# ScalarE starts the first product of 88 slices of the first MoE block with a rank-one term

### What does this kernel compute?

```python
X = fft(fft(x, axis=1), axis=2).real                  # 2 x 3008 x 256
h = X.reshape(6016, 256) @ w_in                       # first block, 2048 hidden features
g = where(h > 0, h, exp(min(h, 0)) - 1)
y = g @ w_out
h = y @ moe2_w_in                                     # second block
out = (max(h, 0) + alpha * min(h, 0)) @ moe2_w_out
```

### What was edited?

For every slice with s >= 4 that is not the one behind a transform (t < 5 and f == FLIP_AT[t]), 88 slices by this rule, ScalarE writes P's bank before TensorE comes to it: UB (the 512-vector of the tile, broadcast over the partitions by a DMA) times v_sb (feature 128's weight for each hidden feature, a scalar per partition). It does so behind the exponential of slice s - 3, once combine(s - 2) has read the bank. TensorE then adds three matmuls onto that bank; the fourth stays in eight slices, and W1e shrinks to the five slices of features that need it. v_sb is made once, by 16 fp32 matmuls with one column (columns128) between up1(0, 1) and up1(0, 2), after all folds of the weights have been read out. The vector for UB is copied once more, in fp32, stored to DRAM and loaded per tile.

```diff
--- before.py
+++ after.py
@@ -47,6 +47,19 @@
 LATE_F = (FOLDS - LATE_FOLDS) * 2
 FOLD_AT = 5
 
+BARE = (0, 1, 2, FLIP_AT[0], FLIP_AT[1])
+
+
+def seeded(s):
+
+    t, f = s // NF, s % NF
+    return s >= 4 and not (t < LAST and f == FLIP_AT[t])
+
+
+def seeds_to(s):
+    return sum(seeded(i) for i in range(s + 1))
+
+
 LOADS = (0, "c47", 1, 2, 3, "w0", "cw", 4, 5, "w1", 6, 7, "cf", 8, 9, 10, 11, 12, "w2", 13, "w3", 14, 15)
 
 def program(nc, x, wa, wb, w2, w3_in, w4_in, alpha, c47, cw, cf, out):
@@ -56,6 +69,7 @@
     e_dram = nc.dram_tensor("e_scratch", [2, B * K2, N1], fp32).ap()
     y_dram = nc.dram_tensor("y_scratch", [NT, PT, YW], fp32).ap()
     w3_dram = nc.dram_tensor("w3_scratch", [PT, NP, NQ7, 2, PT], fp32).ap()
+    u_dram = nc.dram_tensor("u_scratch", [B * K2, N1], fp32).ap()
     w4_dram = nc.dram_tensor("w4_scratch", [PT, NF, 2, D], fp32).ap()
 
     KB = 1024
@@ -74,7 +88,8 @@
     alpha_sb = at("alpha_sb", 36 * KB, [PT, NF], fp32)
     o1 = 36 * KB + 256
     W1 = at("W1", o1, [PT, NF, 4, PT], f32r)
-    W1e = at("W1e", o1 + 32 * KB, [PT, F], f32r)
+    W1e = at("W1e", o1 + 32 * KB, [PT, len(BARE) * PT], f32r)
+    UB = at("UB", o1 + 36 * KB, [PT, 2, TW], fp32)
 
 
     o2 = o1 + 40 * KB
@@ -123,6 +138,9 @@
 
     e_hl = at("e_hl", o6 + 1024, [C47 // 2, 2, 2, N1], f32r)
     warm = at("warm", o6 + 2048, [PT, 1], fp32)
+    v_sb = at("v_sb", o6 + 2112, [PT, NF], fp32)
+    sgn = at("sgn", o6 + 2176 + 512, [PT, 1], fp32)
+    e_f = at("e_f", o6 + 2176, [C47 // 2, 2, N1], fp32)
 
     m64 = [mcf[:, cs * PT:(cs + 1) * PT] for cs in range(2)]
     m64x = [mcf[N1:PT, cs * PT:(cs + 1) * PT] for cs in range(2)]
@@ -164,6 +182,9 @@
         c11_ready, c12_ready, c21_ready, c22_ready = sem("c11_ready"), sem("c12_ready"), sem("c21_ready"), sem("c22_ready")
         acc_done, accp_ready, accm_ready = sem("acc_done"), sem("accp_ready"), sem("accm_ready")
         slope_ready = sem("slope_ready")
+        uf_ready, u_stored, u_in = sem("uf_ready"), sem("u_stored"), [sem("u_in0"), sem("u_in1")]
+        sgn_ready = sem("sgn_ready")
+        v_done, v_ready, seed1_ready = sem("v_done"), sem("v_ready"), sem("seed1_ready")
 
         end_neg, end_slope, end_lo = sem("end_neg"), sem("end_slope"), sem("end_lo")
         block = ctx.enter_context(nc.Block())
@@ -249,6 +270,9 @@
             for part in range(2):
                 sp.dma_start(e_dram[part, 0:two, :], f32(e_hl[0:two, part, 0, :])).then_inc(e_stored, 16)
                 sp.dma_start(e_dram[part, two:two + B, :], f32(e_hl[0:B, part, 1, :])).then_inc(e_stored, 16)
+            sp.wait_ge(uf_ready, 2)
+            sp.dma_start(u_dram[0:two, :], e_f[0:two, 0, :]).then_inc(u_stored, 16)
+            sp.dma_start(u_dram[two:two + B, :], e_f[0:B, 1, :]).then_inc(u_stored, 16)
             sp.wait_ge(e_stored, 64)
             sp.wait_ge(e_zero, 1)
 
@@ -257,12 +281,20 @@
                     src = e_dram[part:part + 1, NQ * t:NQ * (t + 1), :].rearrange("o q k -> o (q k)")
                     sp.dma_start(f32(eo(t, 4)[p:p + 1, :]), src).then_inc(e_in[t % 2], 16)
 
+            def load_u(t):
+                src = u_dram[NQ * t:NQ * (t + 1), :].rearrange("q k -> (q k)").partition_broadcast(PT)
+                sp.dma_start(UB[:, t % 2, :], src).then_inc(u_in[t % 2], 16)
+
             load_e(0)
             load_e(1)
+            sp.wait_ge(u_stored, 32)
+            load_u(0)
+            load_u(1)
             for t in range(NT - 1):
                 if t + 2 < NT:
                     sp.wait_ge(up_done, NF * (t + 1))
                     load_e(t + 2)
+                    load_u(t + 2)
                 store(y_dram, t, t + 1, TW)
             sp.wait_ge(up_done, NF * (NT - 1))
             sp.wait_ge(y_stored, 16 * (NT - 1))
@@ -342,9 +374,11 @@
 
 
             def move_row(n, a, b):
+                bare = [f for f in BARE if a <= f < b]
+                i, k = BARE.index(bare[0]), len(bare)
                 for p, part in ((0, 2), (32, 3), (64, 2)):
-                    row = f32(W1e[p:p + 1, :]).rearrange("p (f c) -> p f c", f=NF)[:, a:b, :]
-                    gp.dma_start(row, f32(W1[0:1, a:b, part, :])).then_inc(w1e_in, 16)
+                    row = f32(W1e[p:p + 1, :]).rearrange("p (f c) -> p f c", c=PT)[:, i:i + k, :]
+                    gp.dma_start(row, f32(W1[0:1, bare[0]:bare[0] + k, part, :])).then_inc(w1e_in, 16)
                 gp.wait_ge(w1e_in, 48 * (n + 1))
                 gp.memset(f32(W1[0:1, a:b, 2:4, :]), 0.0).then_inc(w1_ready, 1)
 
@@ -483,6 +517,7 @@
                     pe.wait_ge(w1l_ready, 2 * (i - 3))
                 if i == 4:
                     pe.wait_ge(ul_ready, 2)
+                    pe.wait_ge(uf_ready, 2)
                 mm(ACC[:, i % 4, :], mcw[:, odd, :], wpm[:, odd, c * 512:(c + 1) * 512], start=True, stop=True).then_inc(w1_done, 1)
 
 
@@ -543,10 +578,17 @@
                 mm(o, W1[:, f, 2, :], eo(t, 3), start=False, stop=False)
                 mm(o, W1[:, f, 3, :], eo(t, 1), start=False, stop=True).then_inc(q_done, 1)
                 o = PQ[:, j, 0:TW]
+                if seeded(s):
+                    pe.wait_ge(seed1_ready, seeds_to(s))
+                    mm(o, W1[:, f, 0, :], eo(t, 0), start=False, stop=False, skip_group_check=True)
+                    mm(o, W1[:, f, 0, :], eo(t, 2), start=False, stop=False, skip_group_check=True)
+                    mm(o, W1[:, f, 1, :], eo(t, 0), start=False, stop=True, skip_group_check=True).then_inc(up_done, 1)
+                    return
+                b = BARE.index(f)
                 mm(o, W1[:, f, 0, :], eo(t, 0), start=True, stop=False)
                 mm(o, W1[:, f, 0, :], eo(t, 2), start=False, stop=False)
                 mm(o, W1[:, f, 1, :], eo(t, 0), start=False, stop=False)
-                mm(o, W1e[:, f * PT:(f + 1) * PT], eo(t, 4), start=False, stop=True).then_inc(up_done, 1)
+                mm(o, W1e[:, b * PT:(b + 1) * PT], eo(t, 4), start=False, stop=True).then_inc(up_done, 1)
 
 
             def product(n, q, bank, w, start):
@@ -568,6 +610,8 @@
                 f, j = s % NF, s % 2
                 m = width(s) - TW
                 pe.wait_ge(lo_ready, s + 1)
+                if s == 0:
+                    pe.wait_ge(v_ready, 1)
                 if f == 0 and s:
                     pe.wait_ge(yp_ready, s // NF)
                     pe.wait_ge(ym_ready, s // NF)
@@ -656,9 +700,18 @@
                     down(b, 2)
                 down(b, 3)
 
+            def columns128():
+                pe.wait_ge(sgn_ready, 1)
+                pe.wait_ge(w1l_ready, 2 * FOLDS)
+                for f in range(NF):
+                    ins = mm(ACC[:, 3, f:f + 1], wpm[:, 0, f * PT:(f + 1) * PT], sgn[:, :], start=True, stop=True)
+                ins.then_inc(v_done, 1)
+
             pe.wait_ge(w1_ready, 1)
-            for f in range(3):
-                up1(0, f)
+            up1(0, 0)
+            up1(0, 1)
+            columns128()
+            up1(0, 2)
             for s in range(3, S1):
                 t, f = s // NF, s % NF
                 if t < LAST and f == FLIP_AT[t]:
@@ -701,6 +754,8 @@
                     act.wait_ge(u_done, 1)
                     for n, (r, o) in enumerate(U_PARTS):
                         fn(e_hl[0:r, 0, n, :], ACC[0:r, 0, o:o + N1], ACT.Copy).then_inc(uh_ready, 1)
+                    for n, (r, o) in enumerate(U_PARTS):
+                        fn(e_f[0:r, n, :], ACC[0:r, 0, o:o + N1], ACT.Copy).then_inc(uf_ready, 1)
                 t1_copy(c)
 
             def eo_hi(t):
@@ -742,6 +797,12 @@
                 j, n = s % 2, width(s)
                 act.wait_ge(neg_ready, s + 1)
                 fn(G[:, j, 0:n], G[:, j, 0:n], ACT.Exp, scale=-1.0).then_inc(act_ready, 1)
+
+            def seed1(s):
+                t, j = s // NF, s % 2
+                act.wait_ge(comb_ready, s - 1)
+                act.wait_ge(u_in[t % 2], 16 * (t // 2 + 1))
+                fn(PQ[:, j, 0:TW], UB[:, t % 2, :], ACT.Copy, scale=v_sb[:, s % NF:s % NF + 1]).then_inc(seed1_ready, 1)
 
             eo_hi(0)
             for i in range(FOLDS - LATE_FOLDS, FOLDS):
@@ -755,6 +816,8 @@
                 if not flip_next and s + 1 < S1:
                     copy_q(s + 1)
                 neg(s)
+                if t < LAST and f == FLIP_AT[t] and seeded(s + 2):
+                    seed1(s + 2)
                 if flip_next and t == 0:
                     eo_hi(t + 1)
                 if s and s < S1 - 1:
@@ -764,6 +827,12 @@
                     eo_hi(t + 1)
                 if flip_next:
                     copy_q(s + 1)
+                elif s + 3 < S1 and seeded(s + 3):
+                    seed1(s + 3)
+                if s == 0:
+                    act.wait_ge(v_done, 1)
+                    fn(v_sb[:, :], ACC[:, 3, 0:NF], ACT.Copy).then_inc(v_ready, 1)
+                    act.wait_ge(v_ready, 1)
 
             def acc_plus(n, d):
                 act.wait_ge(acc_done, 3 * (n - NT + 1) + (d if n == 2 * NT - 1 else 2 * d) + 1)
```

(3 more changed lines are left out.)

### What did one profiled run look like?

One profiled execution on the slowest core, in us unless ns is written; L12 is line 12 of the kernel. 1 busy time (PEld: TensorE's weight loads), 2 busy tenths in 40 slices (PEclk: granted clock), 3 DMA queues, 4 the chain that ended last, 5 costly groups with the idle time before them and its releaser, 6 DMA issues.

```text
span 973.4 us, 12210 instructions
## 1 busy us (share of the span) xinstructions
PE 959.6 (99%) x4450; PEld 800.1 (82%) x4450; DVE 792.6 (81%) x892; ACT 626.9 (64%) x818; POOL 170.0 (17%) x184
## 2 busy tenths in 40 slices
PE   7989999999999999999999999999999999999998
PEld 7878888888888888887888888888888888888887
DVE  5489897897887997889798788788878878878676
ACT  3378887787887887877755555555555555555554
POOL 3468331322311561027100000000000000000000
PEclk9999999999999999999999999999999999999999
DMA  9411120210212345231310110011011001000101
GB/s 255 140 34 44 47 95 1 98 43 10 89 44 80 131 158 228 118 110 53 109 38 1 44 43 1 1 44 44 1 44 43 1 29 54 1 1 1 44 1 39
DMA packets 11736, 57.44 MB, mean 59 GB/s; under 512 B 1738, under 2 KB 2954, under 8 KB 8092
## 3 DMA queue, kind: packets, MB, share of 16 engines
q1 hardware_dynamic: 7660, 30.67, 9.3%
q0 software_dynamic: 4016, 25.99, 7.3%
HBM read 32.75 MB, written 23.88 MB: 58 GB/s over the span
## 4 chain that ended last, share of the span: by engine, by line
PE 59%; DVE 1%; ACT 1%; issue 0%; DVEq 0%; ACTq 0%
PE ACC L611 9%; PE ACC L612 9%; PE ACC L613 9%; PE PQ L561 8%; PE PQ L562 8%; PE PQ L563 8%; PE ACC L579 2%; PE ACC L584 2%; PE ACC L580 2%; DVE Gl L904 1%; PE PQ L542 0%; PE PQ L544 0%; PE PQ L543 0%; PE PQ L548 0%; PE PQ L547 0%; PE PQ L549 0%
## 5 line engine op out<-in xcount | busy, mean ns | idle before, releaser
L579 PE MATMUL ACC<-Gh,W 128*128 128x512 f32 x372 | 144.9, 389 | 1.3 <-DVE Gl L904 1.2
L904 DVE SCALAR_TENSOR_TENSOR Gl<-G,Gh 128x1024 fp32r<-128x1024 f32 (+1 forms) x96 | 122.6, 1277 | 27.0 <-ACT Gh L723 26.2
L580 PE MATMUL ACC<-Gl,W 128*128 128x512 f32 x372 | 143.7, 386 | 0.0
L906 DVE TENSOR_TENSOR Gl<-G,Gh 128x1024 fp32r<-128x1024 f32 (+1 forms) x94 | 113.1, 1203 | 17.6 <-ACT Gh L725 17.3
L881 DVE SCALAR_TENSOR_TENSOR G<-H,G 128x1024 f32<-128x1024 f32 (+1 forms) x96 | 125.8, 1310 | 1.0 <-ACT G L744 1.0
L611 PE MATMUL ACC<-Gh,W 128*128 128x512 f32 (+1 forms) x324 | 124.7, 385 | 0.4 <-DVE Gl L1003 0.4
L613 PE MATMUL ACC<-Gh,W 128*128 128x512 f32 (+1 forms) x324 | 124.5, 384 | 0.0
L612 PE MATMUL ACC<-Gl,W 128*128 128x512 f32 (+1 forms) x324 | 124.5, 384 | 0.0
L725 ACT ACTIVATE Gh<-G 128x1024 fp32r<-128x1024 f32 (+1 forms) x96 | 100.3, 1044 | 36.4 <-DVE G L896 30.5
L896 DVE SCALAR_TENSOR_TENSOR G<-H,G 128x1024 f32<-128x1024 f32 (+1 forms) x95 | 114.5, 1205 | 3.3
L584 PE MATMUL ACC<-Gh,W 128*128 128x512 f32 x372 | 113.4, 386 | 0.0
(11 more groups left out here) (116 smaller groups left out, 1811.4 us busy)
## 6 DMA issues: line engine op xcount, KB each, us to landing
w_scratch<-stage POOLq DMA_DIRECT2D x4, 1792.0 KB, 7.2
xr<-in_x SPq DMA_DIRECT2D x16, 384.0 KB, 11.4
raw<-in_w POOLq DMA_DIRECT2D x24, 256.0 KB, 4.4
W3a<-w_scratch POOLq DMA_DIRECT2D x3, 1792.0 KB, 11.3
y_scratch<-y_st SPq DMA_DIRECT2D x5, 1024.0 KB, 3.9
y_in<-y_scratch SPq DMA_DIRECT2D x5, 1024.0 KB, 4.9
out_y<-y_st SPq DMA_DIRECT2D x5, 1024.0 KB, 3.9
w_scratch<-stage POOLq DMA_DIRECT2D x4, 1024.0 KB, 4.9
```

The costliest lines, as they stand in the source:

```text
L579: mm(o, W2[:, f, 0, sl], Gh[:, j, c:c + w], start=f == 0, stop=False)
L580: mm(o, W2[:, f, 0, sl], Gl[:, j, c:c + w], start=False, stop=False)
L904: stt(Gl[:, j, 0:n], G[:, j, 0:n], bias, f32(Gh[:, j, 0:n]), ALU.add, ALU.subtract).then_inc(lo_ready, 1)
```

### What were the times without the change?

| what | value |
|---|---|
| time, median of 3 (lowest, highest) | 975.06 us (974.78, 975.53) |
| span of the profiled execution | 973.4 us |
| TensorE matmul busy | 959.6 us (99%) |
| VectorE busy | 792.6 us (81%) |
| ScalarE busy | 626.9 us (64%) |
| GpSimd busy | 170.0 us (17%) |
| granted TensorE clock | full in all 40 slices of the page |

### What did the forecast say?

TensorE was taken to set the first block's pace: 975.1 us, less 19.9 for 88 dropped matmuls, plus 3 for the start and 1 for copies, gives 959.2 us; range 956.0 to 965.0.

### What happened to the run time?

Run time went down by 0.82%.

The changed kernel takes 967.36 us (four runs, 964.58 to 969.91) against 975.17 us: a ratio of 0.9918, interval 0.9904 to 0.9932, 7.8 us less. Forecast were 15.9 us less; the time lies above the range.

The account below looks back on a forecast made before the run.

Parts of the forecast that it names:

- just fits: First block, VectorE: no new work; its two gaps of 0.33 us a slice shrink together by 0.23 and still suffice.
- slice of 4.08 us: First block, TensorE: a slice without the W1e matmul, 0.23 us shorter than the old 4.30 us.
- 1 us in all: First block: allowance of 1 us where a copy of sums or a transform's copy comes on top of a slice.
- ScalarE's seed: First block: one 128x512 activation a slice, 582 ns, about 0.5 us back to back; fits ScalarE's 0.87 us gap, about 0.1 left.
- The start: Sixteen fp32 matmuls waiting for VectorE's last fold at 53.3 us, ending near 57.3 us: about 3 us later than before.
- "upper bound" of 3.99 us: At the start: thirty-two records, sixteen such products, took 3.99 us, taken as the most the one-column products would need.
- The way to end slower: First block: ScalarE's or VectorE's instructions stretch to 4.4 us a slice, over 88 slices, giving 987 us; chance of slower 0.06.

### Why was the prediction wrong?

**The main cause: VectorE had no room for the faster pace, and the forecast counted its room in an undisturbed slice only.** The change takes one 0.2265 us matmul out of 88 slices, 19.9 us. With that alone done, nothing put in its place on TensorE or ScalarE, the kernel took 963.3 against 975.8 us: 12.5 us less, so 7.4 us never arrive. The forecast said that VectorE's work "just fits" in a slice of 4.08 us, and allowed 1 us in all for the copies at tile ends and transforms. The slices do run at 4.08 us where nothing comes between. The step that failed is that 1 us, which was drawn from two slices without GpSimd's work and stood for 7.4. The largest part that was isolated, 5.1 us in the changed kernel, is VectorE's stretching beside GpSimd. The rest lies at tile ends, at transforms and in the first tile, and its cause is in part argued.

**Beside GpSimd.** While GpSimd split the second block's data into high and low parts, VectorE's two instructions on G (the ELU's buffer, from which it also forms the low part for the second product) with 896 columns took 1.83 and 1.57 us on average, and up to 2.2. With GpSimd held back they took 1.08 and 1.09, the last tile's slices were 3.85 us instead of up to 4.93, and the loss in tiles 1 to 5 (of 6, counted from 0) fell from 7.5 to 2.4 us. The kernel before had this too (TensorE waited 1.2 us in all for the low part of G), but 0.66 us of gaps a slice on VectorE caught most of it up; now 0.43 are left. The sum of H, which reads a bank and one buffer, took 0.69 us in both. The Trainium skill ("SBUF — State Buffer", section "SBUF: two separate sides") says that VectorE and GpSimd share one pair of SBUF ports under an exclusive lock, which a VectorE instruction with two SBUF inputs needs; the trace agrees, with 1.08 against 1.83 us for one that has two and 0.69 against 0.69 for one that has one.

**At the tiles' ends.** The first matmul of the second product (down) of a tile needs both copies of ACC, VectorE's and ScalarE's, which cannot start before the last down of the tile ahead has ended. Between the two lie now six matmuls of the next product instead of seven, 1.36 instead of 1.59 us, and a copy takes 1.0 to 1.2. With GpSimd quiet the loss is 0.48 to 0.50 us at each of four tiles and 0.22 at the fifth. About 0.23 of each is the missing matmul itself: what is dropped in front of a fixed wait is given back in the wait. Either copy can come last: with GpSimd quiet the four waits are put down to ScalarE's (1.4 us), without ScalarE's seeds to VectorE's, and the loss stays near 0.5 us a tile. For the rest, the order of VectorE's queue was tried: with its copy of ACC ahead of the low part of G the kernel was 2.4 us slower. What makes that rest was not settled, nor what makes the 0.2 us lost at each of four transforms in every kernel.

**The start** was forecast at 3 us. With the sixteen one-column products left out the kernel took 963.9 instead of 967.4 us, 3.5 less; with the seeds out of both kernels 963.3 instead of 967.3, 4.0 less, or 4.7 when each is set against the kernel before on its own chip. The mechanism was right, the size 0.5 to 1.7 us short. The step that failed is the "upper bound" of 3.99 us: the row that it came from ran mostly at full clock, and in the profiled changed kernel the products took 5.91 us, mostly at 1.2 GHz, and the work behind them stayed at 1.2 GHz until about 10 us had passed. In an execution without seeds the same products took 3.79 us at full clock. This also goes with the spread of the runs: those of the changed kernel with a mean clock of 0.998 took 964.6 and 965.9 us, those with 0.995 and 0.996 968.9 and 969.9.

**ScalarE's seed** was forecast to fit, and nearly does. Without it the median was 967.3 instead of 967.4 us; among runs of like clock it was 964.6 against 964.6 and 965.9 (0.998) and 967.2 to 969.1 against 968.9 and 969.9 (0.995 and 0.996). With the products out as well it was 963.3 instead of 963.9, 1.3 us when each is set against the kernel before on its chip. So it costs 0 to about 1.5 us; about 0.6 are seen in the traces, as 0.15 to 0.20 us in a slice behind each of four transforms. The activation is longer than I took it for: 0.68 us, with the next one starting 0.61 to 0.64 us after it, against 0.58 and 0.5. With GpSimd quiet ScalarE was busy for 26.93 of 28 us and TensorE for all 28.

Added up: of the 12.5 us that arrive without products and seeds, 7.8 are left with both. The 4.7 between them are products and seeds: 3.4 and 1.3, or 4.7 and 0, by which of the two is put back last. Each is a difference of medians with a scatter of about 1 us, in part from two chips. The way to end slower, an engine that needs 4.4 us a slice, came true in a few slices beside GpSimd, not in 88.

### What carries over to other kernels?

Before work is taken off the busiest engine, see what share of the next one's time is left in its worst stretches, not in a clean one: here VectorE's 0.66 us of gaps in a 4.3 us slice were what caught up its delays, and a third of them went with the matmul. Look for instructions of an engine that are sometimes longer than usual at equal shape, and for what runs beside them. Where the busiest engine waits for a fixed copy behind its own last instruction, what is dropped between the two comes back as waiting.

### What did the runs show of the hardware?

- Sixteen fp32 products one column wide took as long as sixteen 128 columns wide at full clock, 3.79 and 3.81 us. What differed was the clock. In the changed kernel TensorE was busy for 10.00 of the 10 us from 54 to 64 us at a mean granted clock of 0.52, nearly all of them at 1.2 GHz, and the narrow products took 5.91 us; without the products the clock was 0.83 there, as before the change, and with them 128 columns wide 1.00. It is not the width alone: a kernel with narrow products but no seeds also had 0.83. Over all runs the mean clock was 0.994 to 0.998 with narrow products (13 runs of three kernels), 0.996 to 1.0 without them (8 runs of two) and 0.999 to 1.0 with wide ones (4). The Trainium skill ("TensorE: Matmul & The Clock Gate", section "Part 1: The HAM clock gate") has the clock follow how busy the array has been; here an engine that the profile shows as busy throughout ran at the lower level for nearly 10 us, so the profile's busy share did not tell the clock.
- An activation from SBUF to a PSUM bank with a scale per partition took 0.68 us for 128x512, one from bank to bank 0.58.
